# Step 0 of a fused attention and MLP kernel in direct products instead of block sums, part of them placed among the last attention groups

## What was changed

Step 0 no longer uses block sums. Each of its four hidden tiles is a direct product over both halves of the features, 12 matmuls each, 48 in all, gathered in a PSUM bank of its own (banks 2, 0, 4, 3). The first halves (24 matmuls) stand in slots 15 and 16, the second halves behind the slots. The raw weights are split straight from the load; w_sum and its parts are first made for step 1, and the snapshots and additions that combine products are gone from step 0. The activation sums, which step 1 to 15 still need, are made later, two of them within step 1's vector work. Group 12 and all groups behind it move one step later. The load of the first weights is placed ahead of the key load of pair 3, and that of step 2 ahead of the loads of pair 5. The rest of the diff, not shown, shifts semaphore counts to match.

```diff
@@ -59,14 +59,20 @@
 MADE = (0, 2, 3, 1, 4, 5, 6)
-ORDER_0 = ("P1", "P5", "P6", "P2", "P7", "P4", "P3")
+B12, T2 = 7, 3
+MADE_0 = (0, B12, 6, 2, 1, 3, 4, 5)
+READY_0 = {"C12": 1, "C22": 2, "C11": 3, "C21": 4}
+UPS_0 = 5
 AHEAD = (None, 3, 6, 6)
-ATT_OVER = 13
+ATT_OVER = 14
 TILE = {"C11": 0, "C12": 1, "C21": 2, "C22": 3}
...
@@ -241,16 +247,17 @@
         def step_group(g):
-            return [B_GROUPS + g] if 0 <= g < B_GROUPS else []
+            return [B_GROUPS + g - 1] if 0 < g <= B_GROUPS else []
         def unit_after(g, place):
-            u = KT + (g - place) // GROUPS + 1
-            return [u] if g >= place and (g - place) % GROUPS == 0 and u < UNITS else []
+            n = g - 1 - place
+            u = KT + n // GROUPS + 1
+            return [u] if n >= 0 and n % GROUPS == 0 and u < UNITS else []
         def turned(g):
-            return unit_after(g, 1) if g else [KT]
+            return [KT] if g == 1 else unit_after(g, 1)
         def keys_due(slot):
...
@@ -365,6 +381,8 @@
         def hidden(g, c):
+            if g == 0:
+                return bank[{"C12": 2, "C22": 0, "C11": 4, "C21": 3}[c]][:, 0:HALF]
             return {"C11": ps_y, "C22": ps_y, "C12": ps_z}.get(c, ps_x(g))
...
@@ -421,9 +439,9 @@
             load_value_windows(2)
+            load_weights(0)
             load_keys(3)
             load_queries(3)
-            load_weights(0)
             load_value_columns(3)
...
@@ -437,10 +455,11 @@
                 load_value_windows(u)
-            load_weights(2)
+                if u == KT:
+                    load_weights(2)
             for g in range(STEPS):
-                for u in unit_after(g, 0) if g else []:
+                for u in unit_after(g, 0) if g > 1 else []:
                     load_value_columns(u)
...
@@ -555,17 +574,16 @@
                     normalize(k)
-                for u in unit_starting(slot, L_MEAN + 1):
-                    spread_value_means(u, norm_done, slot - L_NORM + 1)
                 for u in keys_due(slot):
                     spread_key_maxima(u)
+                for u in unit_starting(slot, L_MEAN + 1):
+                    if u == 0:
+                        spread_value_means(u, kwin_done, 2)
+                    else:
+                        spread_value_means(u, norm_done, slot - L_NORM + 1)
                 if slot == 10:
-                    sum_weights(0)
+                    low_raw(0)
                 if slot == 11:
-                    low_raw(0)
-                if slot == 13:
-                    low_sums(0)
-                if slot == 14:
                     low_down(0)
...
@@ -576,8 +594,6 @@
                     sum_weights(g + 1)
-                    if g == 0:
-                        spread_key_maxima(KT)
                     low_raw(g + 1)
...
@@ -595,8 +611,10 @@
                     low_sums(g + 1)
+                if g == 0:
+                    spread_key_maxima(KT)
                 for u in turned(g):
-                    spread_value_means(u, sumlo_done, g + 2)
+                    spread_value_means(u, sumlo_done, g + 1)
                 if part == 0:
...
@@ -684,14 +706,16 @@
                 if ph >= 2:
-                    act.wait_ge(up_done, NP * (LAST[ph - 2] + 1))
+                    act.wait_ge(up_done, ups(LAST[ph - 2]))
+                if ph == 0 and i == T2:
+                    act.wait_ge(up_done, 1)
                 nc.scalar.activation(moved(ph, i)[0], moved_source(ph, i), ACT.Copy).then_inc(xhi_done, 1)
             def keep(g, n):
                 act.wait_ge(up_done, made(g, ("P1", "P6", "P7")[n]))
-                if g:
-                    act.wait_ge(c_done, 3 * (g - 1) + (1, 3, 2)[n])
+                if g > 1:
+                    act.wait_ge(c_done, 3 * (g - 2) + (1, 3, 2)[n])
                 nc.scalar.activation(snap[:, n, :], ps_x(g), ACT.Copy).then_inc(snap_done, 1)
...
@@ -720,34 +744,29 @@
                     value_means(u)
-                if slot == 11:
+                if slot == 9:
                     high_raw(0)
-                if slot == 12:
-                    high_sums(0)
-                    high_moved(0, 0)
-                if slot == 14:
+                if slot == 10:
                     high_down(0, 0)
                     high_down(0, 1)
+                if slot == 12:
+                    high_moved(0, 0)
+                if slot == 13:
+                    high_moved(0, B12)
+                if slot == 16:
+                    high_moved(0, 6)
                     high_moved(0, 2)
-                if slot == 16:
-                    keep(0, 0)
-                    high_moved(0, 3)
-            for i in (1, 4, 5, 6):
-                high_moved(0, i)
-            keep(0, 1)
+            high_moved(0, 1)
             high_raw(1)
-            keep(0, 2)
+            high_hidden(0, "C12")
+            high_hidden(0, "C22")
+            high_moved(0, 3)
             high_hidden(0, "C11")
-            exponent(B_GROUPS)
+            high_hidden(0, "C21")
+            high_moved(0, 4)
             high_sums(1)
-            high_hidden(0, "C22")
-            high_hidden(0, "C21")
-            copy_prob_t(B_GROUPS)
-            value_means(KT)
             high_down(1, 0)
             high_down(1, 1)
-            high_hidden(0, "C12")
             for g in range(1, STEPS):
...
@@ -764,6 +783,8 @@
                 keep(g, 1)
+                if g == 1:
+                    high_moved(0, 5)
                 if more:
...
@@ -873,17 +894,17 @@
                     dve.wait_ge(x_done, 6)
+                    dve.wait_ge(vsum_done, 3)
                     a, b = block_of(x, 0, 1), block_of(x, 0, 0)
                 elif n == 2:
                     dve.wait_ge(x_done, 11)
                     dve.wait_ge(t_dve, 1)
                     a, b = block_of(x, 1, 1), sum_of(0, 1)
                 elif n == 3:
-                    dve.wait_ge(xlo_dve, low_parts(0, 2))
-                    dve.wait_ge(t_dve, 2)
+                    dve.wait_ge(x_done, 11)
                     a, b = block_of(x, 1, 1), block_of(x, 0, 1)
                 else:
-                    dve.wait_ge(xlo_dve, low_parts(0, 3))
+                    dve.wait_ge(t_dve, 2)
                     dve.wait_ge(x_done, B_GROUPS)
...
@@ -967,53 +990,56 @@
                     low_moved(0)
+                    low_moved(B12)
+                if slot == 15:
                     sum_first(1)
-                if slot == 15:
-                    low_moved(2)
+            low_moved(6)
+            low_moved(2)
+            low_moved(1)
+            gate(0, "C12")
+            gate(0, "C22")
+            low_hidden(0, "C12")
             sum_first(2)
+            low_hidden(0, "C22")
+            gate(0, "C11")
+            gate(0, "C21")
             sum_first(3)
+            low_hidden(0, "C11")
+            low_hidden(0, "C21")
             low_moved(3)
+            key_maxima(KT)
             sum_first(4)
-            low_moved(1)
-            low_moved(4)
-            low_moved(5)
-            low_moved(6)
-            key_maxima(KT)
-            for g in range(STEPS):
-                if g:
-                    take_y(g - 1, 0)
+            for g in range(1, STEPS):
+                take_y(g - 1, 0)
+                if g > 1:
                     low_hidden(g - 1, "C12")
-                    for k in step_group(g):
-                        mask_scores(k)
+                for k in step_group(g):
+                    mask_scores(k)
+                if g == 1:
+                    value_sums(KT)
                 add_c11(g)
-                if g:
-                    take_y(g - 1, 1)
+                take_y(g - 1, 1)
                 gate(g, "C11")
-                if g == 0:
-                    mask_scores(B_GROUPS)
-                    value_sums(KT)
-                if g:
-                    take_y(g - 1, 2)
+                take_y(g - 1, 2)
                 low_hidden(g, "C11")
-                if g:
-                    take_y(g - 1, 3)
+                if g == 1:
+                    low_moved(4)
+                take_y(g - 1, 3)
                 for k in step_group(g):
                     invert_sums(k)
-                if g:
-                    take_y(g - 1, 4)
+                if g == 1:
+                    low_moved(5)
+                take_y(g - 1, 4)
                 add_c22(g)
-                if g:
-                    take_y(g - 1, 5)
+                take_y(g - 1, 5)
                 gate(g, "C22")
                 gate(g, "C21")
-                if g:
-                    take_y(g - 1, 6)
+                take_y(g - 1, 6)
                 low_hidden(g, "C22")
                 low_hidden(g, "C21")
                 add_c12(g)
-                if g:
-                    take_y(g - 1, 7)
+                take_y(g - 1, 7)
                 gate(g, "C12")
...
@@ -1130,14 +1156,26 @@
                 last.then_inc(up_done, 1)
+            def first_tile(c, half, count):
+                i, j = int(c[1]), int(c[2])
```

(116 more changed lines are left out.)

3 lines of the change are left out of this document (2 added, 1 removed).

## What the kernel has to compute

```python
scores_all = concat([where(|i - j| < 16, scale * q @ k.T, -1e9),
                     scale * q @ block_max(k).T + log(32)])     # blocks of 32 keys
x = softmax(scores_all) @ concat([v, block_mean(v)])
out = sum over e of p[:, e] * (relu(x @ w1[e]) @ w2[e])         # 4 experts, 1024 hidden
h = out @ w_in                                                  # 2048 hidden
result = (h * sigmoid(1.702 * h)) @ w_out
```

## Baseline

| | |
|---|---|
| time, median of 3 runs | 849.6 us (849.21 to 854.08) |
| the profiled execution | 852.29 us, span 850.5 us |
| PE busy | 822.2 us, 97% |
| DVE, ACT, POOL busy | 540.6, 400.4, 557.9 us |
| chain that ended last | PE 90%, POOL 3%, issue 3%, DVE 3% |

### One profiled run, no edit

One profiled execution on the slowest core, in us unless ns is written; L12 is line 12 of the kernel. 1 busy time (PEld: TensorE's weight loads), 2 busy tenths in 40 slices (PEclk: granted clock), 3 DMA queues, 4 the chain that ended last, 5 costly groups with the idle time before them and its releaser, 6 DMA issues.

```text
span 850.5 us, 13851 instructions
## 1 busy us (share of the span) xinstructions
PE 822.2 (97%) x5008; PEld 806.8 (95%) x5008; DVE 540.6 (64%) x1196; ACT 400.4 (47%) x862; POOL 557.9 (66%) x417
## 2 busy tenths in 40 slices
PE   4967999999999999999999999999999999999998
PEld 4757999999999999999999999999999999999998
DVE  5976556665566656566666666566666566665665
ACT  3763544444444354334334444444455555455541
POOL 3675756566565699855656668877568877566450
PEclk9966999999999999999999999999999999999999
DMA  9953242152111311311311312112112112312102
GB/s 271 278 154 102 94 140 78 50 173 94 50 52 50 109 59 50 118 50 50 118 50 54 115 50 80 70 50 100 50 50 99 50 50 100 124 57 93 50 1 75
DMA packets 26420, 74.72 MB, mean 88 GB/s; under 512 B 14704, under 2 KB 15856, under 8 KB 20208
## 3 DMA queue, kind: packets, MB, share of 16 engines
q1 hardware_dynamic: 26352, 73.84, 26.5%
HBM read 70.66 MB, written 3.17 MB: 87 GB/s over the span
## 4 chain that ended last, share of the span: by engine, by line
PE 90%; POOL 3%; issue 3%; DVE 3%; ACT 1%; DMA 1%; POOLq 0%; DVEq 0%; ACTq 0%
PE bank L1089 29%; PE bank L1091 29%; PE bank L1090 29%; PE bank L1044 2%; PE bank L1055 1%; PE bank L1081 1%; DVE xa L889 1%; POOL prob L479 1%; DMA k_win<-k_w 1%; POOL v_win L489 0%; POOL wd_lo L522 0%; POOL xb_other_lo L529 0%; DVE xb_first_lo L895 0%; DVE masked L837 0%; ACT prob L633 0%
## 5 line engine op out<-in xcount | busy, mean ns | idle before, releaser
L905 DVE TENSOR_TENSOR xa<-bank,xa 128x384 f32<-128x384 f32 x352 | 195.8, 557 | 219.8 <-PE bank L1091 215.3
L1089 PE MATMUL bank<-h_hi,wd_hi 128*128 128x384 f32 x768 | 256.9, 335 | 0.1
L1091 PE MATMUL bank<-h_lo,wd_hi 128*128 128x384 f32 x768 | 256.7, 334 | 0.0
L1090 PE MATMUL bank<-h_hi,wd_lo 128*128 128x384 f32 x768 | 256.6, 334 | 0.0
L522 POOL TENSOR_TENSOR wd_lo<-stage,wd_hi 128x1024 fp32r<-128x1024 f32 x48 | 115.6, 2407 | 164.3 <-ACT wd_hi L672 164.2
L711 ACT ACTIVATE h_hi<-bank 128x384 fp32r<-128x384 f32 x192 | 94.3, 491 | 225.0 <-DVE bank L936 177.6
L1089 PEld LDWEIGHTS bank<-h_hi,wd_hi 128*128 128x128 f32 x768 | 144.2, 188 | 1.0 <-issue 1.0
L1090 PEld LDWEIGHTS bank<-h_hi,wd_lo 128*128 128x128 f32 x768 | 144.2, 188 | 0.0
L1091 PEld LDWEIGHTS bank<-h_lo,wd_hi 128*128 128x128 f32 x768 | 144.2, 188 | 0.0
L510 POOL TENSOR_TENSOR wu_lo<-stage,wu_hi 128x1024 fp32r<-128x1024 f32 x48 | 114.9, 2394 | 0.7 <-ACT wu_hi L660 0.7
L1089 PE MATMUL bank<-xb_other_hi,wu_hi 128*128 128x384 f32 x336 | 112.3, 334 | 0.3 <-ACT snap L695 0.3
(11 more groups left out here) (77 smaller groups left out, 1286.4 us busy)
## 6 DMA issues: line engine op xcount, KB each, us to landing
stage<-weights SPq DMA_DIRECT2D x48, 1024.0 KB, 4.9
k_win<-k_w SPq DMA_DIRECT2D x8, 720.0 KB, 8.8
v_win<-v_w SPq DMA_DIRECT2D x8, 576.0 KB, 9.3
q_bd<-q_t SPq DMA_DIRECT2D x16, 192.0 KB, 8.9
p_bc<-p_rows SPq DMA_DIRECT2D x8, 384.0 KB, 4.7
v_cols<-v_t SPq DMA_DIRECT2D x6, 384.0 KB, 5.7
out<-xa SPq DMA_DIRECT2D x4, 384.0 KB, 7.6
out<-xa SPq DMA_DIRECT2D x8, 192.0 KB, 1.9
```

Source lines behind the costliest of these rows:

```text
L905: nc.vector.tensor_tensor(at, y_bank(g, t), at, ALU.add).then_inc(y_taken, 1)
L1089: nc.tensor.matmul(dst, w_h, a_h, start=first, stop=False, skip_group_check=True)
L1090: nc.tensor.matmul(dst, w_l, a_h, start=False, stop=False, skip_group_check=True)
L1091: return nc.tensor.matmul(dst, w_h, a_l, start=False, stop=last, skip_group_check=True)
```

## Timing with the edit

Run time went down by 0.65%.

The changed kernel takes 844.1 us (median of 20, 842.1 to 851.7) against 849.6 us before; the ratio is 0.9935, interval 0.9922 to 0.9948. So it is faster by 0.65%, inside the forecast range of 836 to 847 us.

What follows compares the result with a forecast made beforehand. TensorE, full over most of the span, was taken as the bound, so reaching that state sooner shortens the kernel nearly one for one: 15.9 - 1.7 - 5.5 - 1 = 7.7 us off 849.6, about 842 us, range 836 to 847.

Steps and rivals of the forecast that it cites:

- the low clock: Ahead of step 1, between 60 and 80 us: TensorE busy 15.1 of 20 us at a granted clock of 0.56 to 0.59.
- The start of step 1: Step 1's first product on TensorE: estimated at 62 us, against 77.9 us in the profile before.
- the term of 15.9 us: Ahead of step 1: its first product was to come 15.9 us earlier, at 62 instead of 77.9 us.
- Three microseconds from GpSimd: Attention groups: with step 0's weight sums off GpSimd's probability queue, they should end about 3 us sooner.
- the unlikely side: The slower outcome, about 853 us, including pair 3's key load behind 1 MB of weights; slower by over 1% had 0.05.
- What is given back: Losses set against the earlier start of step 1: 1.7 us moved work, 5.5 us stalls, 1 us clock.
- 1.7 us of group 12's work: Group 12's scores, transposes and value turn now run inside the busy stretch, costing about 1.7 us.
- 5.5 us of two new stalls: Start of step 1: waits for the last hidden tile's gate and split and for GpSimd's key spread, together about 5.5 us.
- 1 us of clock: Around step 1's new stalls: a dip of TensorE's clock costs perhaps 1 us more.
- Six more matmuls: Step 0: 48 direct matmuls instead of 42 cost 1.0 us, included in the estimated start of step 1.
- the placement: Step 0: 24 of 48 direct matmuls among the attention groups instead of 12 of 42; no separate size given.
- The way to the other side: Late pair 3 keys, half clock through step 1 and a GpSimd stall at the changeover: about 853 us; over 1% slower 0.05.

## Afterwards

### Why the prediction was right, and where its sum was off

**Main cause.** The kernel is faster because the stretch from the transposes of the last attention group of sequence 0 to the first product of step 1 shrank from 25.5 us (49.8 to 75.3, in a second profile of the kernel before, of an execution of 849.5 us) to 12.4 us (50.0 to 62.4). Step 1 and what follows gave 8.2 us of that back. The size is far above the scatter: three profiles with block sums and group 12 in its old place have 25.2 to 27.6 us there, ten with direct products 11.3 to 13.4. TensorE's idle time in the stretch fell from 6.3 to 0.5 us. Its busy time fell from 19.2 to 11.9 us, although it does 48 matmuls in place of 42. In that profile before, 34 of the 42 came about 0.32 us apart, at a granted clock of 0.50 (half of full speed); in the profile after, all but the first few of the 48 came 0.17 us apart, at full clock. That is worth about 5 us (an estimate, 34 times 0.15 us). Another 2.3 us is the scores, value turn and transposes of group 12, which were only moved. The forecast quoted the low clock but gave its return no term. No run separates that return from the waits that went.

Direct products need only the raw halves of the activations and a split of each, while the block products needed chained sums. On the kernel before, the chain of waits shows VectorE ahead of TensorE there, a sum and a split at a time:

```profile
50.51 3.04 DVE xa L889
53.57 0.85 ACT xb_first_hi L688
54.48 1.19 issue
55.67 1.49 DVE xa L889
57.25 1.10 DVE xa L889
```

With group 12's work pulled back to the seam of the kernel before, the stretch took 20.2 us; so some 5 us of the 13 belong to group 12 and 8 to what replaced the block sums. That split rests on one profile of each, and group 12's move alone did not shorten the kernel (851.0 us).

**The start of step 1: the place right, the size off by the baseline.** The forecast said 62 us, and 62.4 was measured. It called that 15.9 us sooner, counted from the 77.9 us of a profile whose execution took 852.3 us, and took the sum off the median of 849.6. This is the step that failed: the term of 15.9 us measured 12.8. A second profile, of an execution of 849.5 us, has step 1 at 75.3 us and 772.5 us behind it, where the first has 772.6. With 12.8 in its place the forecast's own sum gives 845.0 us; the profiled execution took 844.9 and the median is 844.1, where the forecast said 842. The profiled execution's own time stood beside its span and told that it was 2.7 us above the median.

**Three microseconds from GpSimd: right in size, lost again.** The forecast had the attention groups end 3 us sooner with the weight sums gone. With as much work put back (in the kernel with the old load order) step 1 came 2.6 to 5.3 us later and the median 3.9 to 5.3 us higher, so the relief is real. But in the changed kernel group 11's transposes start at 50.0 us, as before. The key load of pair 3, put behind the first weights, lands at 32.4 us and makes TensorE wait 2.98 us before group 9. With the old load order alone the transposes came at 47.2 us and the kernel took 842.0 us, 840.6 in a second series. The forecast knew of this and gave it only to the unlikely side. That the start came out at 62 all the same is in part luck: 3 us off 50.3 leave 14.7 us for the stretch behind, and it took 12.4, which makes up for most of the 2.7 us that the groups came late.

**What is given back: right.** The forecast had 1.7 us of group 12's work moved into the busy part, 5.5 us of two new stalls and 1 us of clock, 8.2 in all. From step 1 to the end the kernel now takes 780.7 us, 8.2 more than 772.5. The stalls are those that were named, 1.45 us before the first down product and 2.35 us before group 12's scores, 3.8 together and so smaller, while the clock took more than its 1 us: from 68 to 72 us it was granted at 0.50, half of full speed, and the scores there took 2.03 us instead of 1.05 and nine matmuls about 0.32 us each instead of 0.17, 2.4 us in all. With the forecast's 1.7 us for the moved work that is 7.9 us.

**Six more matmuls and the placement.** The first cost about 1.0 us at 0.17 us each, as the forecast had it. Of the placement, 24 of the 48 among the attention groups, the forecast said too much: the first of them starts at 52.1 us, behind the last group's transposes, and only six stand ahead of its last values. With all 48 behind the attention groups the stretch took 11.5 us instead of 12.4, and the kernel 844.0 us. Direct products pay here because of what they need not wait for, not because of where half of them stand.

**The way to the other side.** The forecast's story for a slower kernel, 853 us, named the key load, which did slip, stalls at half clock, which were there from 68 to 73 us and not through the step, and a stall at the changeover to the second sequence, which was not: between 200 and 400 us TensorE is busy 199.7 us before and after.

```profile
200.00:400.00 200.00, 199.70 (x1234) 197.10 (x1231) 123.84 (x273) 92.24 (x194) 140.71 (x103) 1.00 0.20 71
```

**What stays open.** None of the edits tried won back the 8 us. With the key spread taken early the wait of 2.35 us went and one of 3.53 us for VectorE came up at 77 us (846.1 us in all); with that cured too, one of 2.6 us for a snapshot came. Four such versions took 779.4 to 783.1 us from step 1 to the end, against 780.7. It looks as if step 1 has a backlog of small work on VectorE and ScalarE, whichever wait is cut; that is argued from where the waits went, and no run took that work away.

### What to carry to other kernels

Before a change is priced from a profile, compare that execution's own time with the median: what it ran late must not be counted as gain. When the first use of a factored scheme waits for its sums, a plainer form with more matmuls can start sooner and win, even though its count is worse. A load moved ahead "to have it early" is paid by the one behind it; here putting 1 MB of weights back behind 1.1 MB of keys and queries gained 2.1 to 3.5 us, and no other edit tried on it gained more.

### What the runs showed of the hardware that was not expected

VectorE's subtraction of 128x768 with both inputs in SBUF takes 0.95 us when GpSimd is idle. Beside GpSimd's subtractions it took far more. In the second profile of the kernel before:

```profile
50.43 3.11 DVE L889 TENSOR_TENSOR xa<-xa 128x768 f32<-128x768 f32 x1
```

```profile
49.65 3.07 POOL L522 TENSOR_TENSOR wd_lo<-stage,wd_hi 128x1024 fp32r<-128x1024 f32 x1
52.68 1.45 POOL L499 TENSOR_TENSOR w_sum<-stage 128x256 f32<-128x256 f32 x1
```

The first GpSimd operation ends at 52.72 us and VectorE's at 53.54, 0.82 us later, nearly its own duration; the next GpSimd operation takes 1.45 us, where it mostly takes 0.73. From these durations they take turns, each for a whole instruction. The Trainium skill, "SBUF — State Buffer", section "SBUF: two separate sides", says so: the shared port pair "is an **exclusive lock**, not a bandwidth split", also for a VectorE instruction with two SBUF inputs against a GpSimd one that reads SBUF; by that rule, the trace agrees. In the changed kernel GpSimd's split of the down weights comes at 42.0 us, ahead of VectorE's sums and splits, and the longest of these takes 1.49 us, beside the weight sums of step 1. So the change relieved VectorE too, which the forecast had not counted; how much of the time that is no run shows.

The clock of TensorE differs between executions of one kernel in the stretch where it is partly idle. With the old load order two profiles were taken: one had 0.50 from 44 to 48 us and 0.58 from 48 to 52, the other 1.00 in both; step 1 began at 60.1 us in the first and 57.4 in the second. So a difference of under 3 us in where step 1 begins, read from one profile of each kernel, tells nothing by itself here.
